# Alternating two kinds of TensorE products one by one in the second layer of a two-layer feed-forward kernel

**Profiler page.** One profiled execution on the slowest core, in us unless ns is written; L12 is line 12 of the kernel. 1 busy time (PEld: TensorE's weight loads), 2 busy tenths in 40 slices (PEclk: granted clock), 3 DMA queues, 4 the chain that ended last, 5 costly groups with the idle time before them and its releaser, 6 DMA issues. The chain is left out here.

```text
span 825.5 us, 17378 instructions
## 1 busy us (share of the span) xinstructions
PE 818.3 (99%) x6110; PEld 793.5 (96%) x6110; DVE 600.3 (73%) x1327; ACT 478.0 (58%) x1102; POOL 173.0 (21%) x278
## 2 busy tenths in 40 slices
PE   8999999999999999999999999999999999999998
PEld 7999999999999999999998999999999999999998
DVE  6777577677876488778899867769566777666674
ACT  7666465556556344534445566767566676567663
POOL 5100000003670087335665710000000000000000
PEclk9999999999999999999999999999999999999999
DMA  6755358877865664699988999888898878888554
GB/s 237 251 169 163 108 179 289 300 237 255 276 225 192 234 204 156 228 329 347 334 301 296 327 370 387 255 249 259 273 328 279 250 241 268 282 269 251 149 166 141
DMA packets 111717, 207.46 MB, mean 251 GB/s; under 512 B 12432, under 2 KB 33936, under 8 KB 111632
## 3 DMA queue, kind: packets, MB, share of 16 engines
q1 hardware_dynamic: 105360, 187.48, 69.2%
q0 software_dynamic: 6272, 18.88, 6.5%
HBM read 151.27 MB, written 55.05 MB: 250 GB/s over the span
## 5 line engine op out<-in xcount | busy, mean ns | idle before, releaser
L911 PE MATMUL hid<-split_mem 128*128 128x384 f32 x1302 | 249.2, 335 | 0.9 <-DVE plain_mem L1774 0.8
L911 PEld LDWEIGHTS hid<-split_mem 128*128 128x128 f32 x1302 | 220.8, 188 | 3.7 <-issue 1.8
L843 PE MATMUL hid<-split_mem 128*128 128x384 f32 (+2 forms) x780 | 147.2, 337 | 0.0
L873 PE MATMUL acc<-split_mem,w_out 128*128 128x384 f32 x768 | 145.1, 337 | 0.0
L843 PEld LDWEIGHTS hid<-split_mem 128*128 128x128 f32 x780 | 133.3, 188 | 2.5 <-issue 2.4
L873 PEld LDWEIGHTS acc<-split_mem,w_out 128*128 128x128 f32 x768 | 133.1, 188 | 1.2 <-issue 0.2
L963 PE MATMUL acc<-w_out,split_mem 128*128 128x256 f32 x576 | 80.0, 282 | 0.6 <-DVE plain_mem L1873 0.5
L963 PEld LDWEIGHTS acc<-w_out,split_mem 128*128 128x128 f32 x576 | 76.6, 188 | 1.8 <-issue 1.1
L773 POOL TENSOR_TENSOR plain_mem<-plain_mem 128x256 f32<-128x256 f32 x88 | 72.1, 819 | 6.3
L1856 DVE TENSOR_TENSOR split_mem<-plain_mem,split_mem 128x384 fp32r<-128x384 f32 x96 | 53.7, 562 | 21.5 <-ACT split_mem L1330 21.1
L1786 DVE TENSOR_TENSOR plain_mem<-hid,plain_mem 128x384 f32<-128x384 f32 x72 | 40.1, 557 | 39.6 <-ACT plain_mem L1292 18.8
(11 more groups left out here) (164 smaller groups left out, 1306.6 us busy)
## 6 DMA issues: line engine op xcount, KB each, us to landing
split_mem<-factors_scratch SPq DMA_DIRECT2D x224, 256.0 KB, 4.0
w_out<-down_scratch SPq DMA_DIRECT2D x168, 256.0 KB, 3.3
factors_scratch<-plain_mem SPq DMA_DIRECT2D x88, 256.0 KB, 3.1
plain_mem<-in_qk SPq DMA_DIRECT2D x15, 640.0 KB, 5.6
plain_mem<-in_v SPq DMA_DIRECT2D x18, 512.0 KB, 4.5
down_scratch<-plain_mem POOLq DMA_DIRECT2D x32, 256.0 KB, 4.0
plain_mem<-in_w_in_a SPq DMA_DIRECT2D x24, 256.0 KB, 3.2
factors_scratch<-split_mem SPq DMA_DIRECT2D x24, 256.0 KB, 3.3
```

What stands on the lines that cost most here:

```text
L843: mm = pe.matmul(hid[f % 2][:, at], w_in[:, f, wi, dc, :], x[t % 2][:, xi, dc, at], start=(dc == 0 and n == 0), stop=(dc == ND - 1 and n = ...
L873: mm = pe.matmul(acc[dc][:, 0:TILE], w_out[:, wi, f, dc * 128:(dc + 1) * 128], g[:, f % 2, gi, :], start=(f == 0 and n == 0), stop=(f == N ...
L911: mm = pe.matmul(product_bank(k, n)[:, 0:TILE], ring[k % 2][:, n, wi, cc * 128:(cc + 1) * 128], xc[n][:, xi, cc * TILE:(cc + 1) * TILE], s ...
```

**Old kernel.**

- median of 3 runs: 828.5 us (828.35 to 830.63)
- profiled execution: 827.34 us, span 825.5 us
- PE busy: 818.3 us (99%)
- DVE, ACT, POOL busy: 600.3 us (73%), 478.0 us (58%), 173.0 us (21%)
- up products (L911), 1302 matmuls of 384 columns: 249.2 us busy, idle before them 0.9 us
- live products (L963) on `acc`, 576 matmuls of 256 columns: 80.0 us busy, idle before them 0.6 us
- granted TensorE clock, from 400 us to the end: 1.00

**Reference program.**

```python
x = attention(q, k, v)                 # 2304 x 512
h = x @ moe_w_in;  r = maximum(h, 0)
x2 = (s * (r * r) + b) @ moe_w_out     # first layer
h = x2 @ moe2_w_in
g = maximum(h, 0) + alpha * minimum(h, 0)
return g @ moe2_w_out                  # second layer
```

**Patch.** In the `else` branch, the matmuls of live products 0, 1 and 2 are no longer issued in blocks of nine between the blocks of six of the up products. One live matmul goes first, and then matmuls of an up product and of a live product take turns one by one. The waits of each product (`product_free`, `live_here`) are split off from its matmuls (`product_step`, `live_step`) and stand ahead of its first one. The matmuls, their operands and their number stay as they are. Live product 3 and up products 0, 1 and 6 stay in blocks.

```diff
                     multiply(k, 0)
                     multiply(k, 1)
-                    live(k - 1, 0)
-                    multiply(k, 2)
-                    multiply(k, 3)
-                    live(k - 1, 1)
-                    multiply(k, 4)
-                    live(k - 1, 2)
-                    multiply(k, 5)
+                    live_here(k - 1, 0)
+                    live_step(k - 1, 0, 0)
+                    product_free(k, 2)
+                    for step in range(6):
+                        product_step(k, 2, step)
+                        live_step(k - 1, 0, step + 1)
+                    product_free(k, 3)
+                    for step in range(6):
+                        product_step(k, 3, step)
+                        if step < 2:
+                            live_step(k - 1, 0, step + 7)
+                    live_here(k - 1, 1)
+                    live_step(k - 1, 1, 0)
+                    product_free(k, 4)
+                    for step in range(6):
+                        product_step(k, 4, step)
+                        live_step(k - 1, 1, step + 1)
+                    live_step(k - 1, 1, 7)
+                    live_step(k - 1, 1, 8)
+                    live_here(k - 1, 2)
+                    for step in range(6):
+                        live_step(k - 1, 2, step)
+                    product_free(k, 5)
+                    for step in range(6):
+                        product_step(k, 5, step)
+                        if step < 3:
+                            live_step(k - 1, 2, step + 6)
                     multiply(k, 6)
```

More of the change, by code:

```diff
@@ L891, in bank_free, with product_free @@
                     pe.wait_ge(quarter_made, 3 * p + (3, 6).index(n) + 1)
-            def multiply(k, n):
+            def product_free(k, n):
                 w, c = divmod(k, PER)
@@ L908, in multiply, with product_step @@
                     pe.wait_ge(summed, 7 * k + (-1, 0, 0, 1, 2, 3, 4)[n])
[L909 to L915, removed]
+            def product_step(k, n, step):
+                cc, m = divmod(step, 3)
+                wi, xi = ((0, 0), (0, 1), (1, 0))[m]
+                mm = pe.matmul(product_bank(k, n)[:, 0:TILE], ring[k % 2][:, n, wi, cc * 128:(cc + 1) * 128],
+                               xc[n][:, xi, cc * TILE:(cc + 1) * TILE],
+                               start=(step == 0 and not (k >= PER and n in (2, 4, 5, 6))),
+                               stop=step == 5, skip_group_check=k >= PER)
+                if step == 5:
+                    mm.then_inc(product, 1)
+            def multiply(k, n):
+                product_free(k, n)
+                for step in range(6):
+                    product_step(k, n, step)
             def gather_first(k, n):
@@ L946, in gather_first, with live_here @@
                     mm.then_inc(pair_down, 1)
-            def live(k, i):
+            def live_here(k, i):
                 v, c = divmod(k - K_V, PER)
@@ L960, in live, with live_step @@
                         pe.wait_ge(joined, 7 * v)
[L961 to L967, removed]
+            def live_step(k, i, step):
+                q, c, (u, m) = live_turn(k, i), (k - K_V) % PER, divmod(step, 3)
+                gi, wi = ((0, 0), (0, 1), (1, 0))[m]
+                mm = pe.matmul(unit(i, u), parts[q % 8][:, gi, u * 128:(u + 1) * 128],
+                               w_ring[q % RING][:, HALF * wi:HALF * (wi + 1)],
+                               start=(c == 0 and opens(i, u) and m == 0), stop=(c == PER - 1 and m == 2),
+                               skip_group_check=True)
+                if step == 8:
+                    mm.then_inc(f_used, 1)
+            def live(k, i):
+                live_here(k, i)
+                for step in range(9):
+                    live_step(k, i, step)
             def deferred(v, d, c):
```

**Outcome.** Run time stayed within half a per cent, up by 0.20%.

The changed kernel takes 830.84 us (median of 22 runs, 829.22 to 833.18), the kernel before 828.83 us (median of 22 runs beside them, 827.65 to 831.16). The ratio, which is not the quotient of the two medians, is 1.0020, 95% interval 1.0012 to 1.0028: slower by about 1.7 us (1.0 to 2.3). That is inside the predicted range, and less than 0.3%, but it is a loss and not the "no change" that was forecast.

A forecast was written before the change was run, and what follows sets the result against it. TensorE was taken to set the time; with no matmul added or removed, 567 alternated live matmuls summing to about zero and no new waits, no change was forecast: 828.5 us, range 823.5 to 832.

The forecast's parts named there:

- the reading of TensorE as the limit: In the second layer's pairs TensorE's matmuls follow each other without a gap at full clock, so it sets the time.
- The copies keep 0.4 us or so: ScalarE's copies for products 2 and 4 end at 605.14 and 608.30 us, before starts near 605.62 and 608.77.
- A change of kind costs nothing, and both sizes carry the same 12 to 14 ns: Live matmuls take 118.5 ns, up matmuls 174 ns; alternating them adds nothing, as in the first layer's last pairs.
- the term put at zero: In the second layer's pairs, the summed effect of 567 alternated live matmuls on TensorE's time: about zero.
- The rival for a faster end: Loads hold narrow matmuls and hide under wide neighbours: 12 ns off each of 567, 6.8 us, 821.7 us; faster: 0.25.
- The rival for a slower end: A copy comes 0.2 us late in each of 21 pairs, giving 832.7 us; slower: 0.22.
- The buffers that are freed 1.4 us later do no harm: Live product 0 ends about 1.4 us later in a pair, which its buffers should bear.

**Why the prediction was right and wrong.**

The prediction was a time of 828.5 us with no change; 830.84 us was measured beside 828.83, a loss of 1.7 us (1.0 to 2.3). The time was within its range (823.5 to 832) and the reading of TensorE as the limit was right, but a loss clear of the noise had been missed.

**The main cause, a little over half of the loss, is one wait in one pair.** Up product 4 adds onto a bank that ScalarE must first copy out behind product 2. In the first pair that alternates, product 4's turn (the moment at which the matmul ahead would let it start) comes eight live matmuls earlier than before, eight times 0.119 us or about 0.95 us. The copy comes no earlier, because in ScalarE's order it stands behind work that waits for VectorE. TensorE stood until 479.70 us where the product's turn was 477.82. The stretch from that pair's first live matmul to live product 3 shows it over the runs:

| order of the first pair | length in the runs, us |
|---|---|
| in blocks (the kernel before, and two kernels with this pair put back) | 8.77, 9.05, 9.26 |
| product 4 alternating (the full change, this pair alone alternating, live product 2 put back into a block) | 10.42, 9.72, 10.09 |
| alternating, ScalarE's copy moved ahead of the work that waits for VectorE | 8.60 |

The means of the first two lines are 9.03 and 10.08, so the wait costs about 1.05 us net of what was lost before. By the count of matmuls it should be 0.95: in each of these six traces the copy came too late for the old turn as well, so the new order gives away just the eight matmuls that stood ahead. With this pair alone alternating the kernel took 830.88 us beside 829.5 before (ratio 1.0021, 1.0007 to 1.0035); with this pair alone in blocks 830.12 (1.0008, 0.9996 to 1.0021); with all pairs alternating and the one copy moved 830.49 (1.0011, 0.9999 to 1.0023). These intervals overlap; what separates the cases is the trace, where the wait is present in the second line of the table and gone in the third. One reason why the times separate so badly: in these traces the pair's first live matmul started anywhere from 474.29 to 479.82 us, though TensorE's program is the same up to there. How long the wait is varies by some tenths of a microsecond with how late VectorE is: one of the two VectorE steps that ScalarE waits for took 0.90 us in the changed kernel's trace and 0.42 in that of the kernel before.

**The rest is pace.** An undisturbed pair takes 11.62 us in place of 11.575. From the first pair's live product 3 to the end of the trace it takes 342.5 us in both kernels whose other 20 pairs are in blocks (the kernel before, and the one with the first pair alone alternating) and 343.3 us in all four whose other 20 pairs alternate one by one or by twos throughout: 0.85 us. Together with the 0.95 to 1.05 us of the wait that is 1.8 to 1.9 us, inside the measured 1.0 to 2.3.

Point by point:

- *The copies keep 0.4 us or so.* The prediction said that the copies which products 2 and 4 need end 0.4 us or so before the new turns. This is the step that failed. It was read from one steady pair (604 to 611 us) and used for all 21. For steady pairs it holds: in the changed kernel the copy that product 4 needs ended at 610.45 and product 4 started at 610.97. But in the first pair behind the first layer ScalarE waits for VectorE, which is still busy with the pair before, and product 4 was 0.25 us late there already before the change. A row of the old trace said so: 478.76 for product 4's start behind a block of live matmuls at 477.44, where every other such block took 1.07 us and not 1.32.
- *A change of kind costs nothing, and both sizes carry the same 12 to 14 ns.* Nearly right: one matmul of each kind in turns takes 294 ns against 292.5 in blocks. But the term put at zero was mis-sized: 0.045 us a pair, about 0.9 us in all, 0.1% of the time and nearly half of the loss. With live product 2 back in one block a pair took 11.59 or 11.60 us, so a good half of it belongs to the mixing of product 5. Why is open: with turns by twos a pair took the same 11.62 us, so it is no price per change of kind.
- *The rival for a faster end, narrow matmuls held back by their weight loads and freed by wide neighbours.* It would have given 12 ns in each of 567 places, 6.8 us. Nothing of it is there: an undisturbed pair got longer, not shorter.
- *The rival for a slower end, a copy that comes late.* The mechanism was the right one. It was priced as 0.2 us in each of 21 pairs; it was 1.05 us net in one pair. The old trace held the better price: product 4 was already late in the first pair, so moving it eight live matmuls ahead costs their 0.95 us there.
- *The buffers that are freed 1.4 us later do no harm.* Right: no wait of TensorE for a transfer turned up in these pairs.

**What to carry to other kernels.**

When matmuls are interleaved, the sum of their times is the small question; ask for each product what it waits for and how many matmuls now stand between that and its turn. Take the slack from the pair where it is least, which here was the first one behind a change of stage and not a steady one: a product that starts later than its block's pace allows is a row to look for in the old trace, even where no wait is marked on it. And before giving up such a change, look at the order in the engine that makes TensorE wait: here one copy, moved ahead of two steps that waited for a third engine, took nearly the whole wait away, though only the trace shows the gain.

**What the runs showed of the hardware.**

A matmul that TensorE had to wait for costs more than the wait: the start behind it came 0.25 us later in place of 0.174, at 479.70 and 479.95 us, and at 497.19 and 497.44 us where live product 2 alone alternated. From the end of ScalarE's copy to the start of the matmul that waited for it went 0.14 to 0.15 us, in both places, so a slack of 0.4 us between a copy's end and its product's turn is really about 0.25.

The up matmuls behind the last live one of the mixed product 5 run at 177 ns (nine in 1.59 us) in place of 173.5 in three kernels (one by one, by twos, live product 2 alone), and with live product 2 in a block the pair is shorter by about this much. The copy that product 5 needs ends only 0.39 us ahead of its turn in the changed kernel, but that is not the reason: in the kernel before it was 0.38 us (611.45 and 611.83), and there the matmuls behind kept the pace of 173.5 ns. The cause stays open.
